# Block inverses exchanged by VectorE transposes instead of through DRAM, dense weights loaded raw into place, and a new order for the beginning

## The edit

- `load_tb`, `store_inverse`, `load_hh` and their DRAM tensor go. `blocks_in(m)` on VectorE turns `a_at` into `a_tb` by four transposes of 32x32 blocks, each on 32 partitions, for both pairs of a group; `blocks_out(m)` turns `a_tb` into `a_hh` by one on 128 partitions. The store of `a_at` to DRAM stays for `load_t12`, the part across the blocks.
- Dense weights are loaded by seven DMAs straight to where their low parts will stand, all issued early, with no ring; ScalarE copies the high part from there and the low part is written over the raw one. The first nine low parts are made by GpSimd, the other nine by VectorE.
- The order of the beginning is new on every engine: key tiles 2 and 3 are loaded and multiplied first, all 18 high parts are made before the gate's, the elimination of group 0 is cut at step 24 for the gate's low part, `r_products(0)` (against a zero state) goes and a memset stands for it.

```diff
@@ sync (SP)
-            store_at(0)
-            store_at(1)
-            load_tb(0)
+            load_kt(2)
+            load_kt(3)
             for i in range(5):
                 load_out_t(i)
             load_ke(1)
-            load_kt(2)
-            load_kt(3)
+            store_at(0)
+            store_at(1)
             load_t12(0)
-            store_inverse(0)
-            load_hh(0)
-            load_hh(1)
...
@@ even_slot, odd_slot of sync
-                if n % GROUP == 0 and n + GROUP < STEPS:
-                    load_tb(n // GROUP + 1)
-                if n % GROUP == 3 and n + 1 < STEPS:
-                    m = n // GROUP + 1
-                    store_inverse(m)
-                    load_hh(2 * m)
-                    load_hh(2 * m + 1)
@@ tensor, first_block
-                    pe.wait_ge(S["rq"], 1)
+                    pe.wait_ge(S["wgl"], 1)
...
-                pe.wait_ge(s_hh[c % 2], 16 * (c // 2 + 1))
+                pe.wait_ge(S["hhr"], c // 2 + 1)
@@ tensor, a_products, b_products, out_products at t == 0
-                    pe.wait_ge(S["lo"], (3, 9, 9)[n])
+                    pe.wait_ge(S["plo"], (3, 9, 9)[n])
...
-                if t == 0:
-                    pe.wait_ge(S["lo"], (6, 12, 12)[n])
+                if t == 0 and n == 0:
+                    pe.wait_ge(S["plo"], 6)
+                elif t == 0:
+                    pe.wait_ge(S["lo"], 3)
...
-                    pe.wait_ge(S["lo"], ND)
+                    pe.wait_ge(S["lo"], ND_VECTOR)
@@ tensor, beginning
             kk_products(0)
             kk_products(1)
+            kk_products(2)
+            kk_products(3)
             pe.wait_ge(S["small"], 48)
+            pe.wait_ge(S["zero"], 2)
             for i in range(PARTS):
                 gate_products(i)
-            kk_products(2)
-            kk_products(3)
             kq_products(0)
-            r_products(0)
             first_block(0)
@@ scalar
             def hi_dense(i):
-                act.wait_ge(s_rd[i % 4], 16 * (i // 4 + 1))
-                copy(dense_piece(i, 0), staged(i).rearrange("p (b w) -> p b w", w=D)).then_inc(S["hi"], 1)
+                act.wait_ge(s_dense[dense_load(i)], 16)
+                copy(dense_piece(i, 0), dense_piece(i, 1).bitcast(F32)).then_inc(S["hi"], 1)
...
             square(0)
             sqrt(0)
-            for i in range(4):
+            for i in range(6):
                 hi_dense(i)
             square(1)
-            for i in range(4, 8):
+            for i in range(6, ND):
                 hi_dense(i)
             gate_hi()
+            sqrt(1)
             u_copy(0)
-            sqrt(1)
             y_copy(0)
             x_split(0)
-            for i in range(8, 12):
-                hi_dense(i)
             odd_slot(1)
@@ vector
             dve.memset(a_s, 0.0).then_inc(S["zero"], 1)
+            dve.memset(pr[:, :, 0:KV_W], 0.0).then_inc(S["zero"], 1)
...
+            def blocks_in(m):
+                dve.wait_ge(S["at"], 2 * m + 2)
+                if m >= 1:
+                    dve.wait_ge(S["hhr"], m)
+                for h in range(2):
+                    for k in range(2):
+                        rows = slice(h * CH + k * Q, h * CH + (k + 1) * Q)
+                        at = a_at[rows, :, :].rearrange("p n (u i) -> p (n u) i", i=CH)[:, :, k * Q:(k + 1) * Q]
+                        dve.transpose(a_tb[rows, :, :].rearrange("p j i -> p i j"),
+                                      at.rearrange("p u i -> p i u")).then_inc(S["tb"], 1)
+
+            def blocks_out(m):
+                dve.wait_ge(S["sub"], SUB_OPS * (m + 1))
+                if m == 0:
+                    dve.wait_ge(S["wgm"], 1)
+                else:
+                    dve.wait_ge(S["umm"], 2 * m)
+                dve.transpose(flat(a_hh).rearrange("p (u i) -> p i u", i=Q),
+                              a_tb.rearrange("p j i -> p i j")).then_inc(S["hhr"], 1)
@@ vector, odd_slot (and lo_dense(12) to (17) of slot 1 gone)
+                if n % GROUP == 3 and n > 3 and n + 1 < STEPS:
+                    blocks_out(n // GROUP + 1)
...
+                if n == 3:
+                    blocks_out(1)
...
+                if n % GROUP == 3 and n // GROUP + 2 < GROUPS:
+                    blocks_in(n // GROUP + 2)
@@ vector, beginning
             at_form(0)
             at_form(1)
-            for i in range(4):
-                lo_dense(i)
+            blocks_in(0)
             sub_begin(0)
-            sub_steps(0, 1, 31)
+            sub_steps(0, 1, 24)
+            v_scale(0)
             gate_lo()
-            v_scale(0)
+            sub_steps(0, 24, 31)
+            blocks_out(0)
             kq_mask(0)
-            for i in range(4, 8):
-                lo_dense(i)
             norm_sum(1)
             norm_guard(1)
+            norm_root(1)
             r_add(0)
             w_form(0)
-            norm_root(1)
             at_form(2)
             at_form(3)
             s_add(0)
             x_split(0)
-            for i in range(8, 12):
+            for i in range(ND_POOL, ND):
                 lo_dense(i)
+            blocks_in(1)
             odd_slot(1)
@@ gpsimd
-            def load_dense(i):
-                if i >= 4:
-                    pool.wait_ge(S["lo"], i - 3)
-                pool.dma_start(staged(i), wm_in[:, dense_columns(i)]).then_inc(s_rd[i % 4], 16)
+            def load_dense(g):
+                pool.dma_start(dense_target(g), dense_source(g).bitcast(F32R)).then_inc(s_dense[g], 16)
...
+            def lo_dense(i):
+                pool.wait_ge(S["hi"], i + 1)
+                pool.tensor_tensor(dense_piece(i, 1), dense_piece(i, 1).bitcast(F32),
+                                   dense_piece(i, 0).bitcast(F32), ALU.subtract).then_inc(S["plo"], 1)
...
-            pool.wait_ge(S["kk"], 2)
-            for i in range(4):
-                load_dense(i)
-            triangle(0)
+            for i in range(2):
+                pool.wait_ge(s_kt[i], 16)
+            load_dense(0)
+            load_dense(1)
             load_out_t(5)
             load_out_t(6)
             load_row(0)
-            for i in range(4, 8):
-                load_dense(i)
-            for i in range(8, 12):
-                load_dense(i)
-            load_row(1)
-            for i in range(12, 15):
-                load_dense(i)
-            triangle(1)
-            for i in range(15, ND):
-                load_dense(i)
+            for g in range(2, len(s_dense)):
+                load_dense(g)
             load_expert_piece(0)
             load_expert_piece(1)
+            triangle(0)
+            for i in range(ND_POOL):
+                lo_dense(i)
+            load_row(1)
+            triangle(1)
```

More of the change, by code:

```diff
@@ L75, in build @@
     at_d = nc.dram_tensor("inverse_in_scratch", [STEPS, U, P, CH], F32).ap()
-    hh_d = nc.dram_tensor("inverse_out_scratch", [STEPS, U, P, Q], F32).ap()
     wsplit = nc.dram_tensor("expert_split_scratch", [E, P, 2 * WE], F32).ap()
@@ L133, in build @@
         b_mid = rb.take(1, 2 * TILES)
-        raw_at = rb.at
         raw = rb.take(2, SPLIT2)
@@ L161, in build @@
         a_n1 = ra.take(1, GROUP * U)
-        a_raw = ra.take(1, SPLIT1)
         a_ke_flat = a_ke.rearrange("p n w -> p (n w)")
@@ L166, in flat @@
             return ap.rearrange("p n w -> p (n w)")
-        raw_ring = [work[:, raw_at + i * SPLIT1:raw_at + (i + 1) * SPLIT1] for i in range(3)] + [a_raw[:, 0, :]]
-        def staged(i):
-            return raw_ring[i % 4]
         OUT_T = [flat(a_hh)[:, 0:2 * D], flat(a_kq)[:, 0:2 * D], flat(a_y), b_y[:, 0, :], flat(a_t12)[:, 0:D],
@@ L227, in build @@
         idx_s = [rb.take(1, 1)[:, 0, :].bitcast(I32) for _ in range(2)]
[L229 to L232, removed]
+        names = """const beta zero kt0 kt1 ke sqd ssd sqin sqrt nch kk at ts0 ts1 tb tri dia sub hhr
+        tw row v2 rq rsub u1 ucp vmm radd umm w ysmm sadd kqmm kqm ycp
+        xtr xh xl am bm acp gm gtr gh gl outmm y2sb qs
+        da0 db0 da1 db1 do0 do1 do2
+        lsb ost small wt0 wt1 wt2 wt3 wt4 wt5 wt6 wgm wgh wgl rch rexp rex rpe rtab grow tabmm raw0 raw1 hi lo plo wdone hs0 hs1 ls0 ls1 rord
         w1a w1b w2a w2b aside cx0 cx1 cxtr cxh cxl h1 hsb hsb1 htr hh hl omm osb gcur sc0 sc1 tabs pch"""
@@ L235, in build @@
         s_kt, s_ts = [S["kt0"], S["kt1"]], [S["ts0"], S["ts1"]]
-        s_tb = [S["tb0"], S["tb1"]]
-        s_hh = [S["hh0"], S["hh1"]]
-        s_rd = [S[f"rd{i}"] for i in range(4)]
+        s_dense = [S[n] for n in ("da0", "db0", "da1", "db1", "do0", "do1", "do2")]
         s_wt = [S[f"wt{i}"] for i in range(PARTS)]
@@ L244, in build @@
         ND, NS = WM // SPLIT1, WE // SPLIT2
+        ND_POOL = 9
+        ND_VECTOR = ND - ND_POOL
         MORE = E * NS
@@ L250, in expert_pieces, with dense_load, dense_source, dense_target @@
             return list(range((t - 1) * MORE // (TILES - 1), t * MORE // (TILES - 1)))
-        def dense_columns(i):
+        def dense_load(i):
```

(63 more changed lines are left out.)

## The computation

```python
def _attn_ref(q, k, v, beta):            # B, H, S, D = 4, 8, 768, 48
    k_n = k / (norm(k) + 1e-06)
    state = zeros((B, H, D, D))
    for t in range(S):
        y[:, :, t] = q[:, :, t] @ state
        v_old = state^T @ k_n[:, :, t]
        state += beta[:, :, t] * outer(k_n[:, :, t], v[:, :, t] - v_old)
    return y

def _moe_ref(x, w_a, w_b, w_out):        # x 3072 x 384, d_ff 1536
    return ((x @ w_a) * (x @ w_b)) @ w_out

def _moe2_ref(x, modality_id, w_gate, modality_bias, w1, w2):   # 8 experts, 384 -> 1024 -> 384
    logits = x @ w_gate + modality_bias[modality_id]
    e = argmax(logits); gate = softmax(logits)[e]
    return gate * (relu(x @ w1[e]) @ w2[e])

reference = _moe2_ref(_moe_ref(_attn_ref(...)))
```

## Baseline

| | |
|---|---|
| time, median of 3 runs | 1031.52 us (1029.87 to 1032.39) |
| span of the profiled execution | 1036.4 us |
| TensorE matmul busy | 917.7 us (89%) |
| VectorE busy | 496.3 us (48%) |
| ScalarE busy | 274.4 us (26%) |
| GpSimd busy | 295.7 us (29%) |
| DMA packets, of them under 512 B | 149,796, 108,975 |
| chain that ended last | PE 63%, DMA 16%, DVE 9%, issue 4% |

### Profiler output for the unedited kernel

One profiled execution on the slowest core, in us unless ns is written; L12 is line 12 of the kernel. 1 busy time (PEld: TensorE's weight loads), 2 busy tenths in 40 slices (PEclk: granted clock), 3 DMA queues, 4 the chain that ended last, 5 costly groups with the idle time before them and its releaser, 6 DMA issues.

```text
span 1036.4 us, 26546 instructions
## 1 busy us (share of the span) xinstructions
PE 917.7 (89%) x10756; PEld 803.9 (78%) x10757; DVE 496.3 (48%) x1039; ACT 274.4 (26%) x505; POOL 295.7 (29%) x555
## 2 busy tenths in 40 slices
PE   1845898999999899899999999999748999999995
PEld 1834787877888687788887787989646999999995
DVE  4853776566546555465445644343472222222221
ACT  2113232222323132222223232323302222223221
POOL 0111133333233233333333333343301222222221
PEclk9998899998999899999999999999958999999998
DMA  7878357765485666856774666444557311181110
GB/s 208 308 184 254 78 187 205 225 204 189 153 210 192 183 209 189 240 169 199 195 224 129 189 206 200 150 151 137 169 174 262 128 46 38 39 287 46 38 38 24
DMA packets 149796, 172.44 MB, mean 166 GB/s; under 512 B 108975, under 2 KB 115505, under 8 KB 148160
## 3 DMA queue, kind: packets, MB, share of 16 engines
q0 software_dynamic: 31232, 115.44, 32.9%
q1 hardware_dynamic: 118464, 55.54, 20.9%
HBM read 101.74 MB, written 69.40 MB: 165 GB/s over the span
## 4 chain that ended last, share of the span: by engine, by line
PE 63%; DMA 16%; DVE 9%; issue 4%; ACT 3%; SPq 2%; POOL 2%; POOLq 1%; DVEq 0%; ACTq 0%
PE pab L564 11%; PE pab L565 10%; PE pab L566 10%; DMA work<-we_in 5%; PE pto L564 3%; PE pto L566 3%; PE pto L565 3%; DMA wbuf<-expert_split_scratch 3%; DVE work L1047 2%; PE px L499 2%; DMA inverse_out_scratch<-work 2%; DVE work L1051 2%; PE pto L610 2%; PE px L553 2%; ACT work L799 2%
## 5 line engine op out<-in xcount | busy, mean ns | idle before, releaser
L1461 POOL DMA_DIRECT2D expert_split_scratch<-work x128 | 69.2, 540 | 399.9 <-DVE work L1100 399.9
L564 PE MATMUL pab<-wbuf,x_hi 128*128 128x512 f32 x432 | 181.8, 421 | 1.3 <-DVE x_lo L1110 1.2
L565 PE MATMUL pab<-wbuf,x_hi 128*128 128x512 f32 x432 | 173.2, 401 | 0.5 <-issue 0.5
L566 PE MATMUL pab<-wbuf,x_lo 128*128 128x512 f32 x432 | 172.9, 400 | 0.0
L1100 DVE TENSOR_TENSOR work<-work 128x384 fp32r<-128x384 f32 x128 | 71.2, 557 | 141.2 <-ACT work L799 141.1
L564 PE MATMUL pto<-wbuf,g_hi 128*128 128x392 f32 x288 | 105.6, 367 | 24.6 <-issue 13.2
L566 PE MATMUL pto<-wbuf,g_lo 128*128 128x392 f32 x288 | 100.9, 350 | 0.0
L565 PE MATMUL pto<-wbuf,g_hi 128*128 128x392 f32 x288 | 100.6, 349 | 0.0
L564 PEld LDWEIGHTS pab<-wbuf,x_hi 128*128 128x128 f32 x432 | 83.1, 192 | 20.2 <-DVE x_lo L1110 1.4
L566 PEld LDWEIGHTS pab<-wbuf,x_lo 128*128 128x128 f32 x432 | 83.1, 192 | 20.0
L799 ACT ACTIVATE work<-work 128x384 fp32r<-128x384 f32 x128 | 66.2, 522 | 120.7 <-DMA work<-we_in 120.7
(11 more groups left out here) (176 smaller groups left out, 1622.7 us busy)
## 6 DMA issues: line engine op xcount, KB each, us to landing
expert_split_scratch<-work POOLq DMA_DIRECT2D x256, 192.0 KB, 3.4
work<-we_in POOLq DMA_DIRECT2D x128, 192.0 KB, 3.9
work<-a_in POOLq DMA_DIRECT2D x12, 1792.0 KB, 8.4
wbuf<-expert_split_scratch SPq DMA_DIRECT2D x24, 768.0 KB
work<-wm_in POOLq DMA_DIRECT2D x18, 384.0 KB, 6.6
work<-a_in SPq DMA_DIRECT2D x12, 512.0 KB, 5.3
inverse_in_scratch<-work SPq DMA_DIRECT2D x12, 512.0 KB, 6.6
work<-a_in SPq DMA_DIRECT2D x6, 768.0 KB, 6.7
```

The source lines that it names most:

```text
L564: pe.matmul(o, a_hi, w_hi, start=first, stop=False)
L565: pe.matmul(o, a_hi, w_lo, start=False, stop=False)
L566: return pe.matmul(o, a_lo, w_hi, start=False, stop=last)
L1461: pool.dma_start(ws_hi[e, c], s_hi[j % 2].bitcast(F32)).then_inc(s_hs[j % 2], 16)
```

## Measured

The edit cost 1.9% of the run time.

The changed kernel took 1052.99 us (1051.22 to 1054.20), the kernel before 1031.95 us in the same comparison; the ratio is 1.0193, 95% interval 1.0168 to 1.0218. The forecast was 1,015 us.

A forecast was written before the change was run, and what follows sets the result against it. The first 110 us were taken as bound by a chain through DMA and VectorE. First block 6 or 7 us earlier and next slot 5 shorter made 12; transposes and traffic 4: 16 less, about 1,015 us, range 1,003 to 1,027.

The forecast's parts named there:

- The transposes mostly hide, in a slot without elimination: Later slots: VectorE gains 6 us of transposes per group, most hidden; together with lighter traffic, 4 us gained.
- A transpose at 1.22 us: VectorE's block transposes of 1,024 elements a partition, each priced like the 1.22 us 128x1024 tensor operation.
- The strongest way to slower: Strided transposes cost several times 1.22 us, hold VectorE 20 us every fourth slot, starve TensorE: about 1,045 us; slower 0.07.
- The elimination begins near 20 us: Beginning, VectorE: products formed by 13.6 us, then four transposes and the 1.26 us triangle; elimination starts near 20, not 28.8.
- The first block 6 or 7 us earlier: Beginning, TensorE: the gate's low part waits for weights landing near 48 to 55 us; first block near 56 us.
- The next slot 5 us shorter: Slot after the first block: some 13 us waiting for nine low parts and four transposes replaces late weights; 5 us gained.
- Both trips through DRAM leave the path: Beginning: the inverse's blocks and the elimination's result no longer pass through DRAM, which had cost waits of 13.96, 7.19 and 9.36 us.
- Less traffic shortens ScalarE's waits for expert pieces: Later slots: fewer small packets cut ScalarE's 112.9 us of waits; together with the transposes, 4 us gained.

## Review

### Why the prediction was wrong

The main cause of the 21 us is the place of the new transposes on VectorE. The four transposes of a group take 8.5 us, stand in one piece at the end of every fourth slot and ahead of the subtraction for which the next slot's first block of matmuls waits. TensorE stood still for 8.6 us in the first of them and 10.0 at most; its waits for first blocks, from 125 to 760 us, grew from 9.4 to 35.7 us. VectorE copies one tile's logits in every slot, and from one copy to the next there are 23 intervals; the four with these transposes between them grew from 146.9 to 173.3 us. With the same transposes put in four places, between other work, the kernel took 1018.26 us instead of 1052.99, and those intervals 144.2 us; with the DRAM trips back from the second group on it took 1018.61.

The forecast had 16 us gained, 12 up to the first of these copies and 4 behind it. In the profiled executions 3.3 us were gained up to it, 17.9 lost from it to the last copy, and 1.1 lost behind that.

- **"The transposes mostly hide, in a slot without elimination": this step failed, and with it the sign.** It set 6 us of work against the time that VectorE has free in such a slot, where the question was what stands behind the piece in program order. VectorE had idle time in the same slot: 3.62 us, waiting for an expert piece, right ahead of the transposes, which stood behind that wait instead of in it. The forecast had 4 us gained for the slots and the lighter traffic together; from the first to the last copy of logits 17.9 were lost.
- **A transpose at 1.22 us: too low.** It took 2.14 us on 32 partitions, 1.75 times as much, and 2.0 on 128, so 10.6 us a group and not 6. Dense on both sides the same transpose measured 1.23 us; the strides in and out cost the rest.
- **The strongest way to slower was the mechanism that came about**, transposes dearer than forecast that starve TensorE in every fourth slot, with 20 us of VectorE for 1,045 us. It took no more than 8.5 us in one piece, 1.75 times the forecast's price where that rival spoke of several times, and slower had been given 7 chances in 100.
- **"The elimination begins near 20 us": 23.7,** by the transposes' price.
- **"The first block 6 or 7 us earlier": it came 0.1 us earlier.** The step named one bound, the last weight's landing, and priced GpSimd's nine low parts at nothing for others. That bound came out: the high parts were done at 49.9 us, where 48 to 55 was forecast. But this was partly luck, for 15 MB at the forecast's 219 to 287 GB/s take 52 to 68 us; 338 GB/s were moved in the first 50 us. VectorE's operations beside GpSimd's subtractions took 1.6 to 2.0 us instead of 0.2 to 0.4, nine times, and the elimination's last seven steps stood behind the gate besides. With GpSimd's low parts left out, the inverses began to leave 5.6 us earlier and the first block started at 56.82 us, where the forecast had it near 56. With all of them on VectorE and the gate's high part made earlier, the first block started at 48.68 us and the kernel took 1042.53 us.
- **"The next slot 5 us shorter": the direction was right, the size not.** The first copy of logits came 3.3 us earlier in all. Nine low parts of VectorE (7.9 us) and four transposes (8.45 us) stood ahead of the first tile's product, and TensorE waited 8.25 us for it; the forecast had 13 us for both. With the DRAM trips back from the second group on, that copy came another 11.2 us earlier, 9.0 of them gained where the first tile's product had waited for the transposes.
- **"Both trips through DRAM leave the path": right.** With the exchange alone changed, the first copy of logits came 13.6 us earlier than before.
- **"Less traffic shortens ScalarE's waits for expert pieces": the waits fell, a gain by them is not shown.** From 170 to 755 us they fell from 112.9 to 100.8 us, and the 19 intervals without transposes were 8.5 us shorter. But with the DRAM trips back from the second group on, and with them most of the traffic (170.87 MB against 172.44 before and 162.99 in the changed kernel), these intervals took 462.0 us, still 5.8 less than before, although ScalarE waited 114.1 us; with the traffic saved and the transposes spread they took 462.8. So no more than 2.7 of the 8.5 us can be put down to traffic, and what shortened them otherwise stays open.
- **Not ended:** the kernel with the DRAM trips in its slots and the one with spread transposes are within 3 us of each other, as 1018.61 and 1018.26 us or, with all low parts on VectorE, as 1010.45 and 1013.29. Which one is better isn't settled.

### What to carry to other kernels

When work moves onto an engine that is half idle, ask for the longest piece that it makes and for what stands behind it in program order, not for the share: the same 8.5 us per group made the kernel 2% slower in one piece and 1.4% faster in four. Put such pieces into that engine's own waits. And before GpSimd is given work as "free help", look at what VectorE does at that time: nine subtractions of 1.8 us there delayed the first part of the elimination by 13.6 us, where VectorE itself needs 7.9 us for nine of them.

### What the runs showed of the hardware that was not expected

- A float32 transpose of 32x32 blocks on VectorE costs 1.23 us per 1,024 elements a partition when both sides are dense, 1.9 when one is strided and 2.1 when both are, while a copy of the same size costs 0.70 dense and 1.12 strided. It costs the same on 32 and on 128 partitions (1.23 and 1.25 dense), so four of 32 cost four times one of 128.
- VectorE's operations with two tensors from SBUF wait for a running GpSimd subtraction on SBUF as a whole: they took 1.6 to 1.8 us for 30 as for 84 elements, against 0.19 to 0.25 alone. A reciprocal of 32 elements beside it took its usual 0.35 us. In the norms a tensor_scalar of 32 elements, with one tensor input, took 1.71 us as well. The Trainium skill, SBUF — State Buffer, "Who interferes with whom", counts tensor_scalar among those that can enter the two-port modes, and so can contend; the trace agrees.
- A standstill of TensorE costs more than itself: after 9 us with 0.40 us of work the granted clock stood at 0.50 for the next 3 us, and matmuls of 128x512 took 0.63 us there, where they took 0.39 to 0.40 from 184.7 us on. The first block's 64 small matmuls took 1.50 us there, and 0.88 in other places; but the granted clock alone does not decide that, for they took 1.50 us at 62.1 us in the kernel with spread transposes too, where it was 1.00.
